# A fused attention, FFN and top-1 MoE kernel: experts visited from most to least loaded, weight loads asked for in another order, two staging buffers for the first expert, and a last tile that ends on its own

## The edit

1. **Order of the experts.** `first_expert` (DVE) ranks the experts by their load among the first 2304 tokens; `turn_e` is that rank, so visits go from the most to the least loaded.
2. **Order of the loads on SP.** w1(1) no longer waits for the gates; then w2(1), w1(2), w2(2), w1(3); from there w1(r) ahead of w2(r-1).
3. **First expert.** Two staging buffers take turns; the second lies over gate weights and waits for the last logits. `FIRST_AT` begins at 9 instead of 10.
4. **`slot_gates`** moves from POOL to DVE, behind `scale_y(1)`.
5. **Expert 1's splits** move from behind tile 3 into tiles 2 and 3.
6. **The last tile** is not run by `tile(j)` with work ahead: all engines run tile `final` behind the chain of `If`s, PE without `mm1(j+1)` and `x_transpose(j+2)`. Its result goes to `y_last`, and its scatter indices are copied before the result is there.

```diff
-FIRST_AT = [10, 12, 14, 16]
+FIRST_AT = [9, 12, 14, 16]
-        stage = arena[:, R_W1:R_W1 + HALF // 2]
+        stage = [arena[:, at:at + HALF // 2] for at in (R_W1, R_IDX - HALF // 2)]
+        y_last = h_sb[:, 0:D]
@@ SP
                 for n in range(4):
-                    if n:
-                        sp.wait_ge((s_w1, s_w2)[(n - 1) // 2], (n - 1) % 2 + 1)
-                    sp.dma_start(stage, weight_half(n // 2, n % 2, e0)).then_inc(s_r0, 16)
+                    if n == 1:
+                        sp.wait_ge(s_lgc, NBLK)
+                    if n >= 2:
+                        sp.wait_ge(s_w1, n - 1)
+                    sp.dma_start(stage[n % 2], weight_half(n // 2, n % 2, e0)).then_inc(s_r0[n % 2], 16)
...
             sp.wait_ge(s_tabs, 1)
+            load_weights(1, 0)
             sp.wait_ge(s_gs, 1)
-            for r in range(1, E):
-                e = expert(r)
-                load_weights(r, 0, e)
-                load_weights(r, 1, e)
+            load_weights(1, 1)
+            load_weights(2, 0)
+            load_weights(2, 1)
+            load_weights(3, 0)
+            for r in range(4, E):
+                load_weights(r, 0)
+                load_weights(r - 1, 1)
+            load_weights(E - 1, 1)
@@ POOL
-            slot_gates()
...
-            with pool.Fori(TA // 2, NT0 // 2) as i:
+            with pool.Fori(TA // 2, NT0 // 2 - 1) as i:
                 tile(2 * i, 0)
                 tile(2 * i + 1, 1)
+            tile(NT0 - 2, 0)
             for j in range(NT0, NT):
                 with pool.If(n_tiles > j):
-                    tile(j, j % 2, j + 3 < NT)
+                    tile(j - 1, (j - 1) % 2, j + 2 < NT)
+            pool.tensor_copy(dst_last, dst_i[:, bass.ds(final, 1)]).then_inc(s_jc, 1)
+            pool.wait_ge(s_jc, final + 1)
+            pool.wait_ge(s_y, final + 1)
+            pool.sem_inc(s_turn, 1)
+            pool.indirect_dma_start(out=out, out_offset=bass.IndirectOffsetOnAxis(ap=dst_last.bitcast(U32), axis=0),
+                                    in_=y_last, in_offset=None, bounds_check=bound, oob_is_err=False
+                                    ).then_inc(s_end, 16)
@@ ACT
             for j in range(1, TA):
                 tile(j, refills=False)
-            split_high(1, 1, 0)
-            split_high(1, 1, 1)
+                if j >= TA - 2:
+                    split_high(1, 1, j - (TA - 2))
...
+            h_high(final)
@@ DVE, first_expert
+                done(dve.scalar_tensor_tensor(key, early_n, float(E), iota_e, ALU.mult, ALU.subtract))
+                done(dve.tensor_tensor(by(pairs, E), outer(key, E), inner(key, E), ALU.is_gt))
+                done(dve.reduce_sum(turn_e, by(pairs, E), AXX))
...
@@ DVE, tiles
             scale_y(1, 1, None)
+            slot_gates()
             h_low(2)
             tile_x_low(4)
             late_gates()
+            split_low(1, 1, 0)
             scale_y(2, 0, 16)
...
             h_low(TA - 1)
             tile_x_low(TA + 1)
+            split_low(1, 1, 1)
             scale_y(TA - 1, 1, 16)
-            split_low(1, 1, 0)
-            split_low(1, 1, 1)
...
+            h_low(final)
+            dve.wait_ge(s_m2, final + 1)
+            dve.tensor_scalar(y_last, ps_y2, gate_s[:, at1(final)], None, ALU.mult).then_inc(s_y, 1)
@@ PE
-            def h_transpose(t):
+            def h_transpose(t, last=False):
...
-                        pe.wait_ge(s_tlo, 2 * t + n - 1)
+                        pe.wait_ge(s_tlo, 2 * t if last else 2 * t + n - 1)
...
             for j in range(NT0, NT):
                 with pe.If(n_tiles > j):
-                    tile(j, j % 2, 16 * (j // 2 + 2), min(2, NT - 1 - j))
+                    tile(j - 1, (j - 1) % 2, 16 * ((j - 1) // 2 + 2), 2 if j + 1 < NT else 1)
+            tile(final, 0, 0, 0)
```

More of the change, by code:

```diff
@@ L179, in build @@
         expert_i = part(E).bitcast(I32)
-        ntile_i = part(1).bitcast(I32)
+        ntile_i = part(2).bitcast(I32)
         nscat_i = part(2).bitcast(I32)
@@ L186, in build @@
         from_top, turn_e, is_first, early_n = (part(E) for _ in range(4))
-        first8, taken = part(1), part(1)
+        first8, taken, dst_last = part(1), part(1), part(1).bitcast(I32)
         assert used[0] <= R_W1
@@ L274, in build @@
         s_tab0, s_pi0 = sem("early_slot_parts_ready"), sem("early_slots_ready")
-        s_r0 = sem("first_weights_loaded")
+        s_r0 = [sem(f"first_weights_loaded{i}") for i in range(2)]
         s_r1, s_r2 = ([sem(f"{w}_half{p}_loaded") for p in range(2)] for w in ("w1", "w2"))
@@ L280, in build @@
         s_sc = [sem(f"scattered{i}") for i in range(2)]
+        s_end = sem("last_tile_scattered")
         s_turn = sem("pool_turns")
@@ L387, in first_weights, with load_weights @@
                 for n in range(4):
-                    if n:
-                        sp.wait_ge((s_w1, s_w2)[(n - 1) // 2], (n - 1) % 2 + 1)
-                    sp.dma_start(stage, weight_half(n // 2, n % 2, e0)).then_inc(s_r0, 16)
-            def load_weights(r, which, e):
+                    if n == 1:
[3 more added lines that the diff above has]
+                    sp.dma_start(stage[n % 2], weight_half(n // 2, n % 2, e0)).then_inc(s_r0[n % 2], 16)
+            def load_weights(r, which):
+                e = expert(r)
                 raw_w, loaded, split = ((raw1, s_r1, s_w1), (raw2, s_r2, s_w2))[which]
@@ L481, in stored @@
                     pool.wait_ge(s_room[s], 16 * (blocks + 1))
[L483 to L490, removed]
             def tile(j, q, more=True):
@@ L688, in _ @@
                 tile(j, refills=False)
-            split_high(1, 1, 0)
-            split_high(1, 1, 1)
+                if j >= TA - 2:
+                    split_high(1, 1, j - (TA - 2))
             act.wait_ge(s_tabs, 1)
             refill(TA, 0, *steer(TA))
-            with act.Fori(TA, NT0) as j:
+            with act.Fori(TA, NT0 - 1) as j:
                 tile(j)
             n_tiles = act.value_load(ntile_i[0:1, 0:1], min_val=NT0, max_val=NT)
+            final = act.value_load(ntile_i[0:1, 1:2], min_val=NT0 - 1, max_val=NT - 1)
             for j in range(NT0, NT):
                 with act.If(n_tiles > j):
-                    tile(j, min(2, NT - 1 - j))
+                    tile(j - 1, 2 if j + 1 < NT else 1)
+            h_high(final)
         @block.vector
@@ L1029, in late_indices, with slot_gates @@
                 dve.tensor_tensor(dst_i[:, TA:TJ], f32s[1], f32s[0], ALU.add).then_inc(s_idx, 1)
+            def slot_gates():
+                g3 = gates.rearrange("p (c w t) -> p c w t", w=3, t=TT)
+                for w in range(3):
+                    dve.tensor_tensor(g3[:, :, w, :], by(sel, TT), inner(gate_b[w], TT), ALU.mult).then_inc(s_gp, 1)
             def late_gates():
@@ L1350, in tile @@
                     mm1(j + 1, 0, nvisit, npar)
-                h_transpose(j)
+                h_transpose(j, ahead == 0)
                 if ahead >= 1:
@@ L1391, in _ @@
             pe.wait_ge(s_tabs, 1)
-            with pe.Fori(TA // 2, NT0 // 2) as i:
+            with pe.Fori(TA // 2, NT0 // 2 - 1) as i:
                 tile(2 * i, 0, 16 * (i + 2))
                 tile(2 * i + 1, 1, 16 * (i + 2))
+            tile(NT0 - 2, 0, 8 * (NT0 + 2))
             n_tiles = pe.value_load(ntile_i[0:1, 0:1], min_val=NT0, max_val=NT)
+            final = pe.value_load(ntile_i[0:1, 1:2], min_val=NT0 - 1, max_val=NT - 1)
             for j in range(NT0, NT):
                 with pe.If(n_tiles > j):
-                    tile(j, j % 2, 16 * (j // 2 + 2), min(2, NT - 1 - j))
+                    tile(j - 1, (j - 1) % 2, 16 * ((j - 1) // 2 + 2), 2 if j + 1 < NT else 1)
+            tile(final, 0, 0, 0)
 def kernel(q, k, v, moe_w_in, moe_w_out, moe2_w_gate, moe2_w1, moe2_w2):
```

43 lines of the change are left out of this document (23 added, 20 removed).

## The computation

```python
def reference(q, k, v, w_in, w_out, w_gate, w1, w2):
    # B=4, H=8, S=768, head dim 64; D = 512, F = 2048, E = 8 experts, FE = 1024
    y = decayed_linear_attention(q, k, v)          # state = gamma*state + k_t v_t^T ; y_t = scale * q_t state
    x = y.transpose(0, 2, 1, 3).reshape(3072, 512)
    h = x @ w_in                                   # 3072 x 2048
    x = softplus(h) @ w_out                        # 3072 x 512
    logits = x @ w_gate                            # 3072 x 8
    expert = argmax(logits, axis=1)
    gate = softmax(logits)[arange(3072), expert]
    for e in range(8):                             # each token goes to one expert only
        m = expert == e
        out[m] = gate[m, None] * (maximum(x[m] @ w1[e], 0) @ w2[e])
    return out
```

## Where the time went without the edit

| what | value |
|---|---|
| timed runs | 1066.83, 1068.23, 1069.54 us, median 1068.23 us |
| the profiled execution | 1069.38 us, of which the span from first to last instruction is 1067.6 us |
| PE busy | 1005.7 us, 94% of the span |
| DVE, ACT, POOL busy | 510.5, 431.9, 170.1 us |
| mean granted TensorE clock | 0.976 of full speed |
| moved by DMA | 92.12 MB, 86 GB/s over the span |

### One profiled run, no edit

One profiled execution on the slowest core, in us unless ns is written; L12 is line 12 of the kernel. 1 busy time (PEld: TensorE's weight loads), 2 busy tenths in 40 slices (PEclk: granted clock), 3 DMA queues, 4 the chain that ended last, 5 costly groups with the idle time before them and its releaser, 6 DMA issues.

```text
span 1067.6 us, 19040 instructions
## 1 busy us (share of the span) xinstructions
PE 1005.7 (94%) x5996; PEld 869.1 (81%) x5997; DVE 510.5 (48%) x994; ACT 431.9 (40%) x757; POOL 170.1 (16%) x177
## 2 busy tenths in 40 slices
PE   4799999999999999999999997998999994999995
PEld 4688888888888888888888996887888873788884
DVE  2562366366366465465454783644223374532431
ACT  1464444444444444444444554224223443432330
POOL 2210011011011011011100002123212140212311
PEclk8899999999999999999999998999999997999998
DMA  6632122021021111211210024045112334831110
GB/s 216 253 110 90 40 73 65 18 92 53 23 87 41 44 65 41 65 46 41 69 41 1 30 80 138 26 185 195 50 49 96 133 130 183 319 118 46 39 37 24
DMA packets 28708, 92.12 MB, mean 86 GB/s; under 512 B 4062, under 2 KB 4190, under 8 KB 23392
## 3 DMA queue, kind: packets, MB, share of 16 engines
q1 hardware_dynamic: 23760, 76.48, 20.5%
q0 software_dynamic: 4880, 14.69, 4.0%
HBM read 78.57 MB, written 13.89 MB: 87 GB/s over the span
## 4 chain that ended last, share of the span: by engine, by line
PE 84%; DMA 4%; DVE 4%; ACT 2%; issue 2%; DVEq 1%; POOL 1%; ACTq 0%; SPq 0%; POOLq 0%
PE ps L1179 24%; PE ps L1194 24%; PE ps L1308 13%; PE ps L1283 13%; DMA arena<-w 3%; PE ps L1145 3%; PE ps L1130 2%; PE ps L1293 2%; PE ps L1158 1%; PE ps L1267 1%; PE ps L1152 1%; DVE W L907 1%; ACT W L620 1%; DVE W L974 1%; POOL arena L441 1%
## 5 line engine op out<-in xcount | busy, mean ns | idle before, releaser
L1194 PE MATMUL ps<-W,GS 128*128 128x512 f32 x1152 | 293.5, 399 | 3.1 <-DVE GS L755 3.1
L1179 PE MATMUL ps<-XS,W 128*128 128x384 f32 x1536 | 292.1, 338 | 4.4 <-issue 2.5
L1179 PEld LDWEIGHTS ps<-XS,W 128*128 128x128 f32 x1536 | 273.7, 189 | 17.2 <-issue 3.7
L1194 PEld LDWEIGHTS ps<-W,GS 128*128 128x128 f32 x1152 | 212.1, 188 | 49.4 <-DVE GS L755 4.2
L1308 PE MATMUL ps<-W,XS 128*128 (+1 forms) x696 | 168.8, 399 | 20.8 <-DVE XS L984 20.8
L1283 PE MATMUL ps<-W,XS 128*128 (+1 forms) x720 | 178.8, 398 | 3.6 <-DVE XS L978 3.6
L1308 PEld LDWEIGHTS ps<-W,XS 128*128 128x128 f32 x696 | 130.8, 191 | 48.1 <-issue 21.7
L1283 PEld LDWEIGHTS ps<-W,XS 128*128 128x128 f32 x720 | 134.2, 190 | 31.0 <-DVE XS L978 4.5
L568 ACT ACTIVATE arena<-ps 128x384 f32<-128x384 f32 x128 | 62.8, 490 | 228.3 <-PE ps L1179 228.3
L751 DVE SCALAR_TENSOR_TENSOR arena<-ps,arena 128x384 f32<-128x384 f32 x128 | 71.0, 555 | 132.7 <-ACT arena L572 132.7
L766 DVE CUSTOM_DVE_ANT_0 arena<-arena 128x512 bf16<-128x512 f32 x168 | 129.9, 811 | 0.0
(11 more groups left out here) (156 smaller groups left out, 690.8 us busy)
## 6 DMA issues: line engine op xcount, KB each, us to landing
arena<-w SPq DMA_DIRECT2D x32, 1024.0 KB, 7.0
arena<-kT SPq DMA_DIRECT2D x24, 256.0 KB, 2.8
arena<-qT SPq DMA_DIRECT2D x24, 256.0 KB, 3.1
arena<-v SPq DMA_DIRECT2D x24, 256.0 KB, 4.1
arena<-k SPq DMA_DIRECT2D x24, 256.0 KB, 4.2
x_rows<-arena SPq DMA_DIRECT2D x24, 256.0 KB, 4.8
arena<-w_in SPq DMA_DIRECT2D x4, 1024.0 KB, 7.2
arena<-w_out SPq DMA_DIRECT2D x4, 1024.0 KB, 6.2
```

The costliest lines, as they stand in the source:

```text
L1179: last = pe.matmul(ps_h[g % 2], w_in_s[a][:, g // 4, k_, (g % 4) * P:(g % 4 + 1) * P], xs[half][b][:, k_, :], start=(k_ == 0 and a + b == ...
L1194: last = pe.matmul(ps_x[s], GS[:, g % 2, a, s * P:(s + 1) * P], w_out_s[b][:, g, :], start=(g == 0 and a + b == 0), stop=(g == GF - 1 and ...
```

## A guess before measuring

PE, busy 94%, bounds the kernel; the largest gap was mm2 waiting 20.8 us for DVE's low half of h. -15.6 - 4.2 - 0.6 - 6.5 - 3.0 = -29.9 us took 1069.4 to 1039.5, 1038 as median; range 1034 to 1043.

## Measured

Run time went down by 2.6%.

| | before | after |
|---|---|---|
| median of the runs of one chip (range) | 1068.88 us (1066.83 to 1070.69) | 1040.95 us (1037.87 to 1045.99) |
| the profiled execution; its span | 1069.38; 1067.6 us | 1037.87; 1036.1 us |
| PE busy | 1005.7 us, 94% | 993.4 us, 96% |
| mean granted clock | 0.976 | 0.987 |

The ratio is 0.9744 (95% interval 0.970 to 0.979). The prediction said 1038 us and faster by more than 0.3%. The time lies inside its range (1034 to 1043); single steps of it hold less well than their sum. The changed kernel's profiled execution is the fastest of its four, and the one of before lies 0.5 us above its median. So the profiles differ by 31.5 us, the medians by 27.9; of the changed kernel run again the medians also differ by 27.9 (experiment 1).

The account below looks back on a forecast made before the run.

Parts of the forecast that it names:

- Order of visits and loads: Tiles 15 to 18: of 19.4 us lost there, 3.8 come back elsewhere, so -15.6 us (-10 to -19).
- Expert 1's splits: Tile 4: subtractions hidden in DVE's waits, 1.4 us still lost to register reads; -4.2 us (-1.9 to -5.6).
- slot_gates: Steering: DVE's comparison no longer held by POOL, PE's wait ahead of mm1(3,0) goes; -0.6 us (0 to -0.6).
- First expert: Up to mm1 of tile 0: loads land earlier, mm1 at 655.3 instead of 660.18; -6.5 us (-1 to -8).
- rival 1: The gather of tile 0 bounds the first expert's part, landing 3.9 us late; 1042 us; chance 0.11.
- Last tile: Mm2(28) starts sooner and the last scatter no longer waits for its index copy; -3.0 us (0 to -6).
- T28 = T27 + 9.3: Mm2(28) starts 9.3 us after mm2(27) instead of 12.24, one half of h behind DVE's work; -2.9 us.
- half of 1.6: Last tile: PE's 2.8 us idle may slow the clock; half the 1.6 us cost counted, +0.8 us.
- 2: Gap moves to the small visits at the end, w1(7) 3 us later, slow clock; 1045 us; chance 0.16 with rival 5.
- Rival 3: DVE's registers cost nothing and no clock falls: tiles 4, 23, 26, 28 lose nothing; 1032.6 us; chance 0.07.
- Rival 4: Four loads in a row land late, 12.4 us lost at each of tiles 18, 21 and 24; 1075 us; chance 0.02.
- rival 5: Counts of the first 2304 tokens sort visits otherwise than tiles, two small ones early; chance 0.16 with rival 2.

Follow-up runs that it names:

- control: The changed kernel run again with no edit: 1040.21 us, ratio 0.9734 to the kernel before.
- experiments 2 and 3: The changed kernel with SP's load order as before (1042.43 us), and the changed kernel with experts visited by number as before (1041.54 us).
- best: The changed kernel with DVE's first subtraction back at step 10 and tile 4's steering read ahead of a subtraction that waits for ACT: 1036.66 us, ratio 0.9707.
- experiment 6: The changed kernel with slot_gates back on POOL, behind the gather of tile 4: 1040.02 us, ratio 0.9734.
- old_tail: The changed kernel with the last tile run by tile(j) again, with mm1 and x_transpose of tiles that do not exist: 1041.28 us, ratio 0.9751.
- experiments 4 and 10: The changed kernel without the code of four skipped tiles (1037.84 us), and best with the Ifs of the last tiles nested (1033.73 us).

## Review

### Why the prediction was right, and where it was not

**Order of visits and loads: 15.6 predicted, 17.0 measured.** T3 to T27 had lost 318.70 - 24 x 12.24 = 24.9 us, of which T4 - T3 and the slow mm2(4) made 3.93 + 1.64 = 5.6; 19.4 were left. Now 298.05 - 293.76 = 4.3 are lost, 1.96 at tile 4 and 2.3 behind it. Of the losses that I expected back, tile 24's two splits cost 1.2 us (1.6 said), tile 25's wait for w1(7) 0.9 (2.0 said; 2.1 and a slow mm2 in control) and tile 23 0.2 (0.2). ACT waited for no load at tiles 18, 21 and 24: four loads in a row do land in time. What the prediction did not see is that sorting and the new order of loads each remove the large gap alone (experiments 2 and 3), and that sorting alone gives the whole step.

**Expert 1's splits: 4.2 predicted, 3.6 measured.** 1.96 us are lost at tile 4 instead of 1.4. The cause named, DVE's own reading of registers, is borne out by `best`: with the reads ahead of a wait the gap is gone.

**`slot_gates`: 0.6 predicted.** The 5.26 us of the comparison became 0.41, and the gap of 0.61 us went. What it is worth in time is too small for these runs. The Trainium skill ("SBUF — State Buffer", section "SBUF: two separate sides") has DVE, in an instruction with two SBUF inputs, and a GpSimd instruction that reads SBUF lock a shared port pair against each other for a whole instruction; the pair of 5.26 and 0.41 us for one instruction agrees with it. Its order does not come out so clearly: the page gives the pair to the one that starts first, and the profile puts the start of the comparison 0.63 us ahead of POOL's multiplications (experiment 6). Which of POOL's work held it back is open: a gather's issue alone did not, for in the changed kernel the 0.41 us lie beside one (683.04 to 684.09).

**First expert: 6.5 predicted.** Right nearly line by line: the new gap at strip 9 1.22 us (1.4), strip 14 at 649.81 (649.8), mm1 at 654.97 (655.3). The gather of tile 0 cost 0.23 us: rival 1 did not come, although its issue took 2.97 us beside DVE's subtraction, as the one of the earlier trace rows did. (What the Trainium skill says in "SBUF — State Buffer", section "SBUF: two separate sides", of descriptors that GpSimd cannot write, and on which the rival drew, is said of a DVE operation in a 2-port mode, which a subtraction of two inputs is not; the two rows show the delay, and not what is blocked.) T3 moved by 9.3 us where 6.5 + 0.6 = 7.1 were foreseen. Mm1's 5.2 and its 1.5 of clock make 6.7; most of the rest is that the stretch behind the last logits, slow before (which I had left as it is), ran at full speed in this profile. Control and four other kernels have it slow by about 1.6 us, so this part belongs to the execution rather than to the change.

**Last tile: 3.0 predicted, 0.4 measured** from T27 to the scatter (19.95 to 19.58: 1.7 + 0.4 saved, 1.6 given back by the slow mm2, 0.1 by a later `scale_y`); `old_tail` measures the same 0.36. This is the step that failed, in its size: "T28 = T27 + 9.3" and "half of 1.6" for the clock. I took ACT's and DVE's halves to set mm2(28), but PE itself came late: `h_transpose(28)` stands behind the way past four tiles, 2.56 us after mm2(27). These 2.56 us, small work of 1 us and another 1.18 us of gap also brought the lower level in full (granted clock 0.52 in mm2(28) up to 1022 us). Without the jumps T28 - T27 is 9.00 and 9.01 us and mm2(28) is fast (experiments 4 and 10): the 9.3 was sound for everything but the jumps. With the 1.1 us behind the scatter, which the prediction did not have, the edit is worth 1.5.

**The sum.** 31.5 us against 29.9: 1.4 more from the order, 0.6 less at tile 4, 2.2 more up to T3, 2.6 less from the last tile, and 1.1 behind the last scatter's issue that no step of mine had. It came out close because misses of both signs met, which is luck; some of them belong to this execution, for by the medians 27.9 us were saved.

**Rivals.** 2 is half seen in control (w1(7) late, one slow mm2, 3.1 us), far from its 7. Rival 3 fell: time was lost ahead of mm2 of tiles 4, 25 and 26, and one mm2 was slow. Rival 4 fell with ACT's waits at tiles 18, 21 and 24, which did not come; rival 5, with the splits at the tiles foretold.

### What to carry to other kernels

When work is cut from the end of an unrolled chain of conditions, what an engine passes on the way out comes onto the path: nest the conditions, or put the last work where no skipped code lies ahead of it. Two edits aimed at one stall need a run of each alone: here either removed the large gap, and the order of visits alone gave the whole step. A few register reads cost nothing where the engine would wait anyway; moved there, 5.33 us of idle time on DVE gave PE back 1.96.
